# A top-1 gate's logits taken from each output tile of the layer before it

### What does this kernel compute?

```python
# chunked attention with memory slots -> x of shape [3072, 512]
x = attn_out.transpose(0, 2, 1, 3).reshape(B * S, H * D)
# layer 1: noisy top-2 of E = 8 experts, D = 512, F = 1024
logits = x @ w_gate
noisy = logits + np.log1p(np.exp(x @ w_noise)) * noise
top2 = np.argpartition(-noisy, 2, axis=1)[:, :2]
# softmax over the two; out[mask] += w * (relu(x @ w1[e]) @ w2[e])
...
# layer 2, on the output x2 of layer 1: top-1 of 8 experts
logits = x2 @ w_gate                      # [3072, 512] @ [512, 8]
expert_idx = np.argmax(logits, axis=1)
gate_w = softmax(logits)[np.arange(N), expert_idx]
for e in range(E):
    mask = expert_idx == e
    out[mask] = gate_w[mask, None] * (np.maximum(x2[mask] @ w1[e], 0.0) @ w2[e])
```

### Which lines change?

The logits of the second gate are linear in x2, so each weighed output tile contributes its own part. The eight rows of the second gate's weights, each broadcast to 128 partitions, are held on chip. For each tile VectorE takes eight dots over 512 elements (a product whose sum goes to one column; the product itself goes to an unused PSUM bank), and GpSimd adds the tile's 128 x 8 results to `logits_d` in memory with a second indirect DMA. ScalarE doesn't overwrite the tile before its dots are done. The gate pass over x2 (loads, transposes, splits, products on 16 columns, transposes back) is gone; the two batches' logits are loaded from `logits_d`. GpSimd gathers a tile one further ahead and in another order, the low halves of four weight pieces of the second layer are made before the second routing instead of after it, and TensorE gets other idle products in place of those it had.

```diff
 class SecondGate:
 
 
-    AHEAD = 8
-
-    def __init__(self, nc, ctx, scratch, c, sem, x2_d, w_both, w_high):
-        self.c, self.sem, self.x2_d, self.w_both, self.w_high = c, sem, x2_d, w_both, w_high
+    def __init__(self, nc, ctx, scratch, c, sem, x2_d, logits_d):
+        self.c, self.sem, self.x2_d, self.logits_d = c, sem, x2_d, logits_d
         n = max(COUNT2)
-        self.x_in = [scratch(f"g_x{i}", [P, GT, P]) for i in range(self.AHEAD)]
+        scratch("g_early_high", [P, NSTAGE, F])
...
+    def load_logits(self, act, b):
+
+        lo, hi = AT2[b], AT2[b] + COUNT2[b]
+        rows = self.logits_d[(lo + 1) * P:(hi + 1) * P, :].rearrange("(t p) e -> p t e", p=P)
+        act.dma_start(self.lg[:, lo:hi, :], rows).then_inc(self.sem(f"g_lg{b}"), 16)
...
-    def transposes(self, pe, u):
-
-        pe.wait_ge(self.sem(f"g_in{u % self.AHEAD}"), u // self.AHEAD * 16 + 16)
-        if u >= 4:
-            pe.wait_ge(self.sem("g_low"), u - 3)
-        for i in range(GT):
-            mm = pe.transpose(self.ps_x[u % 4][:, i * P:(i + 1) * P], self.x_in[u % self.AHEAD][:, i, :],
-                              self.c["ident"][:, :])
-        mm.then_inc(self.sem("g_turned"), 1)
...
-    def product(self, pe, u):
-
-        g, cc = divmod(u, DC)
-        pe.wait_ge(self.sem("g_low"), u + 1)
-        if cc == 0 and g >= 2:
-            pe.wait_ge(self.sem("g_lt"), g - 1)
-        out = self.ps_l[g % 2][0:2 * E, :]
-        pe.matmul(out, self.w_both[:, cc, :, :].rearrange("p a e -> p (a e)"), self.x_hi[u % 4][:, :],
-                  start=(cc == 0), stop=False)
-        pe.matmul(out, self.w_high[:, cc, :, :].rearrange("p a e -> p (a e)"), self.x_lo[u % 4][:, :],
-                  start=False, stop=(cc == DC - 1)).then_inc(self.sem("g_p"), 1)
...
-    def high(self, act, u):
-
-        act.wait_ge(self.sem("g_turned"), u + 1)
-        if u >= 4:
-            act.wait_ge(self.sem("g_p"), u - 3)
-        act.activation(self.x_hi[u % 4][:, :], self.ps_x[u % 4][:, :], ACT.Copy).then_inc(self.sem("g_high"), 1)
...
-    def low(self, dve, u):
-
-        dve.wait_ge(self.sem("g_high"), u + 1)
-        dve.tensor_tensor(self.x_lo[u % 4][:, :], self.ps_x[u % 4][:, :], self.x_hi[u % 4][:, :].bitcast(F32),
-                          ALU.subtract).then_inc(self.sem("g_low"), 1)
...
+            sp.wait_ge(sem("place_done"), 3)
+            x.load_cols(sp, gate_rows)
             x.load_rest(sp)
 
-            sp.wait_ge(sem("x2_whole"), 1)
-            for u in range(UNITS):
-                g.load(sp, u)
...
             x.gather(pool, EARLY)
+            m = x.tiles_but_one(pool)
             x.scatter(pool, 0)
-            m = x.tiles(pool)
             pool.wait_ge(s("xt_done"), EARLY + 1)
             x.keep_gate(pool, EARLY)
             x.gather(pool, EARLY + 1)
+            pool.wait_ge(s("xt_done"), EARLY + 2)
+            x.keep_gate(pool, EARLY + 1)
+            x.gather(pool, EARLY + 2)
+            x.add_logits(pool, 0)
             x.pool_loop(pool, 1, m)
-            pool.sem_inc(sem("x2_whole"), 1)
 
             g.hot_rows(pool, COUNT2[0] - ROWS_BY_POOL, COUNT2[0]).then_inc(sem("g_hot_pool"), 1)
-            pool.wait_ge(sem("g_prob_out"), 16)
+            x.all_added(pool, m)
...
-            g.keep_busy(pe, 10, 1)
-            for u in range(-3, UNITS - 4):
-                g.transposes(pe, u + 3)
-                if u < -1:
-                    g.keep_busy(pe, 1, 1)
-                if u >= 0:
-                    g.product(pe, u)
-                if u >= 2 and (u - 2) % DC == DC - 1:
-                    g.back(pe, (u - 2) // DC)
-            g.transposes(pe, UNITS - 1)
-            g.keep_busy(pe, 1, 1)
+            g.keep_busy(pe, 30, 0)
             g.ranks(pe, 0)
-            g.keep_busy(pe, 1, 1)
-            g.back(pe, 4)
-            g.product(pe, UNITS - 4)
-            g.keep_busy(pe, 3)
+            g.keep_busy(pe, 4)
             for i in range(3):
                 pe.wait_ge(sem("g_hot"), i + 1)
                 g.early_places(pe, i * 4, i * 4 + 4)
+                g.keep_busy(pe, 1)
...
-            for u in range(UNITS - 2):
-                g.high(act, u)
-                if u >= 7 and (u - 7) % DC == 0:
-                    g.copy_lt(act, (u - 7) // DC)
-            g.exp(act, 0)
-            g.high(act, UNITS - 2)
-            g.high(act, UNITS - 1)
-            g.copy_lt(act, 4)
-            g.copy_lt(act, 5)
             for j in range(NSTAGE):
                 act.wait_ge(sem(f"stage_in{j}"), (E + 1) * (16 * NCHUNK // NSTAGE) + 16)
                 act.activation(weights[:, 2 * NCHUNK + j, :], stage[:, j, :], ACT.Copy).then_inc(sem("w_high"), 1)
+            act.wait_ge(s("logits_whole"), 1)
+            g.load_logits(act, 0)
+            g.load_logits(act, 1)
+            g.exp(act, 0)
+            g.exp(act, 1)
...
             dve.sem_inc(z.s("y_ready"), 1)
             dve.sem_inc(z.s("l2_done"), 1)
-            for u in range(UNITS - 4):
-                g.low(dve, u)
-                if u >= 8 and (u - 8) % DC == 0:
-                    g.copy_logits(dve, (u - 8) // DC)
-            g.copy_logits(dve, 3)
+            for j in range(NSTAGE):
+                early_low(j)
             g.choose(dve, step, 0)
-            g.low(dve, UNITS - 4)
             g.probs(dve, step, 0)
             g.slots(dve, step, 0)
...
-            g.copy_logits(dve, 4)
             step(dve.scalar_tensor_tensor(out=g.late[:, :], in0=g.total[:, 0:1], scalar=float(EARLY2 * P),
                                           in1=g.total[:, 0:1], op0=ALU.max, op1=ALU.subtract))
-            g.hot_places(dve, 0, 10)
-            g.copy_logits(dve, 5)
             g.choose(dve, step, 1)
-            g.hot_places(dve, 10, COUNT2[0]).then_inc(sem("g_hot"), 1)
+            g.hot_places(dve, 0, COUNT2[0]).then_inc(sem("g_hot"), 1)
+            g.probs(dve, step, 1)
+            g.slots(dve, step, 1)
             z.low_x(dve, 0)
-            g.slots(dve, step, 1)
             g.hot_rows(dve, COUNT2[0], NT)
...
+    def load_cols(self, sp, rows):
+
+        for to, frm in ((self.cols_wide, rows[0:E - 2, :]), (self.cols_rest, rows[E - 2:E, :])):
+            sp.dma_start(to[:, :, :], frm.unsqueeze(0).to_broadcast([P, *frm.shape]))\
+              .then_inc(self.sem("cols_in"), 16)
+
+    def dots_done(self, t, more=0):
+
+        return t * BY_DVE + (3 * BY_DVE + len(self.ps_unused) - 1 + more)
+
+    def dots(self, dve, t, n=BY_DVE, end=False, last=False, more=0):
+
+        s, y, logits = self.s, self.xg_b if end else self.y, self.logits_end if end else self.logits
+        dve.wait_ge(self.sem("cols_in"), 32)
+        dve.wait_ge(s("y_ready"), t + 2)
+        if not end:
+            dve.wait_ge(s("logits_free"), t + (1 if last else 2))
+        unused = self.ps_unused
+        at = BY_DVE + more + (BY_DVE if last else 0) if end or last else 0
+        for e in range(n):
+            dve.wait_ge(s("dotted"), t * BY_DVE + (2 * BY_DVE + more + e))
+            dve.scalar_tensor_tensor(out=unused[(at + e) % len(unused)][:, :], in0=y[:, 0:DM], scalar=1.0,
+                                     in1=self.cols[e], op0=ALU.mult, op1=ALU.mult,
+                                     accum_out=logits[:, e:e + 1]).then_inc(s("dotted"), 1)
+
+    def add_logits(self, pool, t, end=False, more=0):
+
+        s, to_row, logits = self.s, self.to_row_end if end else self.to_row, self.logits_end if end else self.logits
+        if not (isinstance(t, int) and t == 0):
+            pool.wait_ge(s("logits_added"), t * 16)
+        if end:
+            pool.sem_inc(s("logits_free"), 1)
+        pool.wait_ge(s("dotted"), self.dots_done(t, more))
+        pool.nop(nofuse=True)
+        at = bass.IndirectOffsetOnAxis(ap=to_row[:, 0:1].bitcast(U32), axis=0)
+        pool.indirect_dma_start(self.logits_d, at, logits[:, :], None, bounds_check=NPAD - 1,
+                                oob_is_err=True, compute_op=ALU.add).then_inc(s("logits_added"), 16)
+
+    def idle_products(self, pe, t):
+
+        pe.wait_ge(self.s("turned"), t * 2 + 2)
+        pe.matmul(self.ps_h[:, 1, :].rearrange("p (a n) -> p a n", a=4), self.ident[:, :],
+                  self.ident[:, :].unsqueeze(1).to_broadcast([P, 4, P]), start=True, stop=True)
...
         if not end:
             act.wait_ge(s("y_free"), t if last else t + 1)
+            if self.add and not (isinstance(t, int) and t == 0):
+                act.wait_ge(s("dotted"), self.dots_done(t, -2 * BY_DVE if last else -BY_DVE))
         act.wait_ge(s("gated"), t + 1)
...
@@ -1775,6 +1725,8 @@
             self.splits(dve, frm, mid)
             self.turn(dve, t + 1)
             self.low_x(dve, t + 2)
+            if self.add:
+                self.dots(dve, t - 2)
             self.splits(dve, mid, to)
             self.low_h(dve, t, end)
 
@@ -1787,11 +1739,16 @@
         dve.nop(nofuse=True)
         self.splits(dve, frm, mid)
         self.low_h(dve, m + 1)
+        if self.add:
```

(140 more changed lines are left out.)

67 lines of the change are left out of this document (21 added, 46 removed).

### What did one profiled run look like?

How to read it: one execution, slowest core, us unless ns; L and a number is a source line. 1 busy time by engine, 2 the same in 40 slices (tenths; PEclk the granted TensorE clock), 3 DMA queues, 4 the chain that set the end, 5 groups by cost and what they waited for, 6 DMA issues and landing times. The chain is left out here.

```text
span 1137.5 us, 29741 instructions
## 1 busy us (share of the span) xinstructions
PE 1083.8 (95%) x7969; PEld 875.7 (77%) x7970; DVE 641.5 (56%) x1348; ACT 272.1 (24%) x528; POOL 333.5 (29%) x486
## 2 busy tenths in 40 slices
PE   5988888999999999999999999989999999999997
PEld 4767676888888888888888888856678888877786
DVE  2778696463553643634636446317886236666863
ACT  3556311121212121212121212115211221112112
POOL 2004443332232322323323323220133223333332
PEclk9999899999999999999999999999999999999999
DMA  8999937786775875866858666559287547777973
GB/s 318 327 382 357 324 118 202 208 246 182 213 213 139 218 207 145 246 174 179 235 151 228 198 154 197 139 132 241 83 263 233 183 137 214 239 233 233 292 230 109
DMA packets 126990, 242.33 MB, mean 213 GB/s; under 512 B 17454, under 2 KB 70878, under 8 KB 126960
## 3 DMA queue, kind: packets, MB, share of 16 engines
q1 hardware_dynamic: 48608, 108.84, 29.3%
q10 hardware_dynamic: 61728, 90.25, 24.7%
q0 software_dynamic: 16624, 42.88, 17.1%
HBM read 165.97 MB, written 76.73 MB: 213 GB/s over the span
## 5 line engine op out<-in xcount | busy, mean ns | idle before, releaser
L1632 PE MATMUL moe_ps_h<-weights,moe_x_hi 128*128 (+1 forms) x640 | 251.4, 393 | 4.0 <-DVE moe_h_turned L1741 2.1
L1632 PE MATMUL moe_ps_y<-weights,moe_h_hi 128*128 (+1 forms) x616 | 247.5, 402 | 6.3 <-issue 3.9
L1633 PE MATMUL moe_ps_h<-weights,moe_x_hi 128*128 (+1 forms) x640 | 249.6, 390 | 0.0
L1633 PE MATMUL moe_ps_y<-weights,moe_h_hi 128*128 (+1 forms) x616 | 240.4, 390 | 0.0
L1750 DVE SCALAR_TENSOR_TENSOR moe_h_lo<-moe_h_moved,moe_h_hi 128x256 fp32r<-128x256 f32 x308 | 110.3, 421 | 227.5 <-ACT moe_h_hi L1712 227.4
L1637 PE MATMUL moe_ps_h<-weights,moe_x_lo 128*128 (+1 forms) x640 | 171.5, 390 | 0.1
L1712 ACT ACTIVATE moe_h_hi<-moe_h_moved 128x1024 fp32r<-128x1024 f32 x77 | 81.7, 1062 | 365.1 <-PE moe_ps_y L1637 294.2
L150 DVE TENSOR_TENSOR weights<-stage,weights (+1 forms) x128 | 156.7, 1225 | 19.7 <-DVE weights L144 19.7
L1637 PE MATMUL moe_ps_y<-weights,moe_h_lo 128*128 (+1 forms) x616 | 152.1, 389 | 0.0
L1632 PEld LDWEIGHTS moe_ps_h<-weights,moe_x_hi 128*128 128x128 f32 x640 | 120.6, 188 | 34.7 <-issue 7.8
L1741 DVE STREAM_TRANSPOSE moe_h_turned<-moe_ps_h 128x512 f32<-128x512 f32 x160 | 107.5, 699 | 58.1 <-issue 33.4
(11 more groups left out here) (273 smaller groups left out, 887.9 us busy)
## 6 DMA issues: line engine op xcount, KB each, us to landing
stage<-in_w SPq DMA_DIRECT2D x128, 512.0 KB, 4.6
h_d<-moe_h_turned ACTq DMA_DIRECT2D x80, 512.0 KB, 3.1
moe_h_moved<-h_d ACTq DMA_DIRECT2D x320, 128.0 KB
v_sb<-in_v SPq DMA_DIRECT2D x24, 520.0 KB, 5.7
k_sb<-in_k SPq DMA_DIRECT2D x24, 368.0 KB, 5.7
x_d<-zero SPq DMA_DIRECT2D x27, 260.0 KB, 5.8
q_sb<-in_q SPq DMA_DIRECT2D x24, 256.0 KB, 4.5
x_d<-x_sb ACTq DMA_DIRECT2D x24, 256.0 KB, 5.6
```

The source lines that it names most:

```text
L1632: pe.matmul(out, a_hi, b_hi, start=(i == 0), stop=False)
L1633: pe.matmul(out, a_hi, b_lo, start=False, stop=False)
```

### How fast was the old version?

| what | value |
|---|---|
| time, median of 3 runs | 1142.91 us (1139.82 to 1144.98) |
| profiled execution, its own time | 1139.21 us |
| profiled execution, span | 1137.5 us |
| PE busy | 1083.8 us (95%) |
| PEld busy | 875.7 us (77%) |
| DVE busy | 641.5 us (56%) |
| ACT busy | 272.1 us (24%) |
| POOL busy | 333.5 us (29%) |

### What did the forecast say?

TensorE was taken to set the first layer's pace, 11.35 us a tile, with VectorE overrunning it in tiles that split weights. 1142.9 + 36 (dots) - 22 (gate pass removed) gave about 1157 us, range 1130 to 1188 us.

### What happened to the run time?

New time over old: 1.1047, so slower.

The changed kernel takes 1261.63 us (median, 1257.30 to 1264.37) against 1141.37 us for the kernel before in the same runs: a ratio of 1.1047, with a 95% interval of 1.0998 to 1.1096. It is 120 us slower; I had forecast 1157 us, in a range from 1130 to 1188 us.

The account below looks back on a forecast made before the run.

Parts of the forecast that it names:

- That the layer would become slower because VectorE has no room: First expert layer: eight dots per tile overrun VectorE's time in tiles that also split weight pieces, +36 us.
- That the second indirect add costs nothing in the loop: First layer's loop on GpSimd: no cost per tile; the add with its landing priced once, 5.7 us, after the loop.
- That nothing else is paid: Whole kernel: the sum held only +36 us and -22 us, with no term for the first layer's start.
- That the removed gate pass is worth 22 us: Between the layers: second routing's places 18 us earlier, second batch and weight pieces split ahead about 4 us more: -22 us.
- The strongest other side: First layer: VectorE's sequencer runs ahead, issue gaps vanish, dots cost under 12 us: about 1130 us; chance of faster 0.21.

### Why was the prediction wrong?

**The main cause, outright.** The change made the first layer 135.8 us longer and gave 16.2 us back after it; with 5.0 us ahead of the layer that is the 124.6 us between the two profiled executions, and 120 us between the medians. Two things made the layer longer. The larger is VectorE's eight dots a tile, for which it has no room in the tiles that also split weights: with eight such dots on constants put into the kernel before, and nothing else, the layer took 60.4 us more, and in the changed kernel dots over an eighth of the columns gave 96.1 us back. The other is a wait on GpSimd, which stood still in every tile until its add of the logits had landed: with the row numbers of that add in an array of their own, and all else as changed, the layer took 60.9 us less (659.1 against 720.0 us, 1200.6 us in all). The two prices overlap: with short dots the same wait cost 28.5 us, so 32.4 us of the loss come only when both are there. With both cures at once 11.2 us are left, at the two ends of the layer.

**That the layer would become slower because VectorE has no room: right in kind, too small.** I had put it at +36 us, and it is 60.4 us. The length of VectorE's turns came out near: I had reckoned 0.62 us a dot and 26.6 us for a tile with three weight pieces and one with one; measured are 0.65 us and 16.0 + 11.3 = 27.3 us, 4.6 us over two periods of 11.35 us. That it came so near is partly luck. I had put the busy time without dots at 9.2 and 5.4 us, but 8.48 and 4.81 us of 11 scaled to 11.35 us are 8.75 and 4.96 us, so that my sum should have been about 25.7 us; and the gaps between the operations, which I had put at 2 us a pair, are some 3 us with the dots in place. The standing still came near too: I had forecast about 5 us for each of seven or eight experts, and TensorE stood still 42.4 us more than before, 5.3 us for each of eight. Of the 9.2 us by which an expert's two pairs run over, some 4 us were absorbed by this estimate, where I had said 3 us. What I had put at nothing is what follows a standstill. For the same products TensorE was busy 598.0 us instead of 580.0 us, 18.0 us more; its granted clock was 0.98 in the mean and had been 1.00. The 42.4 and the 18.0 us are the 60.4 us. TensorE's named waits between 200 and 750 us are 29.0 us for VectorE's transposes, which have to be done before it can write the next hidden tile, and 6.0 us for its low halves. In the tiles without pieces VectorE catches up, as low halves only 10.1 us apart show, but that gives TensorE none of the stood-still time back.

**That the second indirect add costs nothing in the loop: this step failed.** I had priced the add of logits once, at the layer's end, and looked only at VectorE in the loop. GpSimd is a sequential engine with three DMAs a tile now, and the diff makes it wait for the landing of the third before it writes the next tile's row numbers. In a tile without weight pieces that closed chain took 12.73 us, against 11.35 us that TensorE needs: 6.5 us of it lay between the issue of the logits' add and the next add of outputs. Behind it TensorE waited 47.9 us (200 to 750 us) for gathers; with the array of its own this was 0.5 us. ScalarE's wait for the buffer to be released was not a mark of that chain: 74.0 us in the changed kernel (300 to 800 us) and 83.1 us with the array of its own, where GpSimd comes to the release late because it waits for VectorE's dots. The chain could be read from the diff and from the 5.7 us from issue to landing that I had used myself, had I laid the instructions of a tile end to end on GpSimd as I did on VectorE. Neither miss alone explains the distance to my range: without this wait the kernel took 1200.6 us, still above 1188 us.

**That nothing else is paid: not so at the layer's start.** From the first add to x2 to the second it took 31.3 us instead of 16.3 us, and 23.8 us with both cures. There TensorE waited 5.98 us for a gather instead of 1.18 us, while the 2 MB of broadcast gate rows were being loaded; no run separates that load. With the array of its own alone this stretch took 26.6 us, against 15.3 us in the kernel before with dots on constants. These 11.3 us are most of the 14.5 us by which the first of these two layers is the longer one (659.1 against 644.6 us), so in the loop between the ends the dots cost about the same in both.

**That the removed gate pass is worth 22 us: near.** The places of the second routing came 17.3 us after the last add of the first layer instead of 35.9 us, 18.6 us earlier where I had said 18. From the last add to the end of the kernel it was 16.2 us less, so the 4 us that I had added for the second batch and the weight pieces split ahead didn't come, and 2.4 us of the gain were lost again.

**The strongest other side**, that VectorE's issue gaps vanish and the dots fit into idle time, did not come about. The gap that is put down to issue ahead of a one-piece tile fell from 1.83 to 0.96 us, but the one ahead of a three-piece tile was still 1.82 us, and such a tile took VectorE 15 to 16 us.

**What the dots do to GpSimd.** The two costs don't simply add. The wait for the landing is worth 60.9 us with full dots and 623.9 - 595.4 = 28.5 us with dots over an eighth of the columns; the same closed chain took 12.73 us in one case and 10.05 us in the other. GpSimd's rows show part of that. Two of its groups from 200 to 750 us, first in the kernel before, then in that kernel with eight dots on constants a tile, where GpSimd's program is unchanged (count | busy, mean ns of one | idle before):

```profile
L1581 POOL DMA_INDIRECT moe_xg<-x_d,moe_from_row x48 | 54.2, 1128 | 41.4 <-DMA x_d<-moe_y,moe_to_row 30.5 <-POOL moe_from_row L1575 10.9
L1590 POOL COPY routes_gate<-moe_xg x48 | 9.3, 193 | 117.5 <-PE moe_ps_x L1625 105.0 <-issue 12.5
```

```profile
L1595 POOL DMA_INDIRECT moe_xg<-x_d,moe_from_row x44 | 54.5, 1240 | 38.0 <-POOL moe_from_row L1589 27.7 <-DMA x_d<-moe_y,moe_to_row 8.5 <-issue 1.8
L1604 POOL COPY routes_gate<-moe_xg x44 | 14.4, 327 | 67.9 <-PE moe_ps_x L1639 51.3 <-issue 16.5
```

With VectorE's dots running, the copy of one gate column takes 327 instead of 193 ns and the issue of a gather 1240 instead of 1128 ns, with the same instructions. In the changed kernel the gather's issue takes 1295 ns in the mean of the same window, and the wait for the landing is 3.81 us in the tile with the chain of 12.73 us, against 2.26 us in the one of 10.05 us, with short dots. The Trainium skill, page "SBUF — State Buffer", section "SBUF: two separate sides", says that VectorE and GpSimd share a pair of ports as an exclusive lock, and that a VectorE operation with two SBUF inputs takes it against a GpSimd operation that reads SBUF. The dots are such operations and the longer copy agrees with it. How much of the 2.68 us between the two chains it explains no run here separates, and the later landing isn't explained by it; that stays open.

**The wait can be moved; dropping it was not tried.** An array of their own for the row numbers moves the wait for the landing behind the next add of outputs, and the 60.9 us came back with the wait still there. The Trainium skill, page "DMA: Bandwidth & Descriptors", section "Rules for kernel authors", says that an accumulating DMA reads its destination and writes it later, and that another write landing in between is lost, so one has to wait for the earlier DMA's semaphore. No run here leaves that wait out, so none shows it.

**TensorE's clock has a share in both costs.** Over the whole first layer the granted clock was 1.00 (2.4 GHz) before, 0.97 in the changed kernel, 0.98 in the kernel before with dots on constants, and 0.99 with the row numbers in an array of their own. The loss sits in short stretches at the lower level (1.2 GHz) behind a standstill: after a wait of 2.45 us for VectorE's transposes the products started 0.43 us apart instead of 0.23 us. As an estimate from these means, the changed kernel lost 0.03 x 720 = some 22 us of TensorE's time this way, the dots on constants 0.02 x 645 = some 13 us of their 60.4 us. With the array of its own the clock was 1.00 from 400 to 700 us and the layer still 74.9 us too long, so it is a part of the loss and not its cause.

### What carries over to other kernels?

Work moved out of a pass and into a pipelined loop is paid once per tile: lay every instruction of one period end to end for each engine it touches, the descriptor-issuing one too, and compare with the period of the bottleneck, for the worst tile and not for the mean. A wait for a DMA's landing that guards a small scratch array (here 128 row numbers) puts the latency into every turn of a sequential engine, and what goes beyond the bottleneck's period is paid; here it was 28.5 to 60.9 us over some 51 tiles, and a second array for the row numbers took it away. Price a standstill of TensorE with what follows it as well: here 42.4 us of standing still came with 18.0 us of longer products.

### What I had not expected of the hardware

- Eight dots on constants, whose sums nobody reads, made GpSimd's untouched instructions longer: the gate copy from 193 to 327 ns, the gather's issue from 1128 to 1240 ns.
- The sum of a product over 512 elements appears as an extra instruction of 0.14 us, which starts together with the next product; from start to start it is 0.65 us. No run here has the product without its sum.
- An indirect add of 4 KB (128 rows of 8 float32) takes as long as that of a whole output tile: 5.0 us each from issue to landing in the medians from 200 to 750 us of the changed kernel, where a gather took 4.0 us. GpSimd's issue of the small one takes 1.9 us in the mean and that of the tile 1.7 us.
